# A gated linear attention with two expert layers on one core: two elementwise sums placed on GpSimd, the order ahead of the first wide update rewritten, two key rows of the first pair copied by VectorE

### What is the reference?

```python
mag = np.sqrt(a_re * a_re + a_im * a_im)
scale = np.minimum(mag, 0.999) / (mag + 1e-06)
new_re = ar * S_re - ai * S_im          # ar, ai: a_re, a_im times scale
new_im = ar * S_im + ai * S_re
S_re, S_im = new_re + k v, new_im
y[t] = q[t] @ S_re
```

### What was edited?

It moves the instruction of `sums` and that of `half_sums` to POOL for all pairs but the first ones (pairs 2 to 15 for `sums`, 1 to 15 for `half_sums`); `half_sums` goes there as soon as `phase` is done (semaphore `phase_set`), `sums` after `update(t, 2)` is done. On DVE the order within a stage is changed: the first scores are taken out ahead of the second half of `first_queries`; `decay` goes ahead of `half_angle`, which is cut in two parts with `double(t, 1)` between them; `update(t, 1)` goes ahead of `level_scores(t, 1)`, which now follows `phase`; `magnitude` is cut in three parts set around `double(t, 5)` and `update(t, 5)`. On ACT `angle` moves behind `repeat_decay` and `decay_wide`, and the squares are computed a stage later (for pair t+2). On PE scores number 2 go ahead of `increments`. Ahead of stage 0, DVE copies the key rows 0 and 1 of pair 0 out of PSUM in place of ACT, and ACT no longer computes squares(2) there.

```diff
@@ -177,7 +177,7 @@
...
             squared rooted z_done h_done angle n_done cs_done turn_out r_twice r_wide y_out act_step
-            summed den_done r_done half_done phase_in phi_done rotated updated evacuated states dve_step
+            summed phase_set den_done r_done half_done phase_in phi_done rotated updated evacuated states dve_step
             scored last_out turned inc_done y_filled tri_set zeros_set zeros_out
...
@@ -203,9 +203,10 @@
...
 
+        by_vector = lambda kind, u, f: u == 0 and (kind == "r" or (kind == "k" and f < 2))
         turn_outs, count = [], 0
-        for kind, u, _ in fill_order:
-            count += kind != "phase" and (kind, u) != ("r", 0)
+        for kind, u, f in fill_order:
+            count += kind != "phase" and not by_vector(kind, u, f)
             turn_outs.append(count)
...
@@ -455,11 +456,9 @@
...
             step(act.activation(lg, m2, ACT.Ln, bias=bias[:, 0:1]))
-            rows_out("k", KT[0], 0, 0)
             settle()
...
             act.activation(w0, lg, ACT.Exp, scale=-0.5)
-            rows_out("k", KT[0], 0, 1)
             root_squared(1)
...
@@ -467,7 +466,6 @@
...
             reciprocals(1)
-            squares(2)
             for t in STAGES[2:]:
...
@@ -477,12 +475,13 @@
...
                     act.preload_act_table_set("trig_and_small")
-                    angle(t + 1)
                     repeat_decay(t + 1)
...
                     decay_wide(t - 1)
+                if live(t + 1):
+                    angle(t + 1)
                 if t == LAST:
...
@@ -494,8 +493,8 @@
...
                         rows_out("r", RT[(t + 1) % 2], t + 1, f)
-                if live(t + 3):
-                    squares(t + 3)
+                if live(t + 2):
+                    squares(t + 2)
                 if live(t + 2):
...
@@ -538,6 +537,24 @@
...
 
+            def half_sums(u):
+                S = by_chunk(sg)
+                pool.wait_ge(s["phase_set"], u)
+                pool.wait_ge(s["turned"], fill_no["phase", u - 1, 1] + 1)
+                pool.tensor_tensor(pt, S[:, :, 0:4:2], S[:, :, 1:4:2], ALU.add).then_inc(s["phase_in"], 1)
+
+            def sums(u):
+                pool.wait_ge(s["squared"], u + 1)
+                pool.wait_ge(s["den_done"], u)
+                pool.tensor_tensor(m2, sx, sy, ALU.add).then_inc(s["summed"], 1)
+
+            for t in STAGES[2:]:
+                if live(t + 1):
+                    half_sums(t + 1)
+                if live(t + 2):
+                    pool.wait_ge(s["updated"], update_no(t, 4))
+                    sums(t + 2)
+
         @block.vector
...
@@ -574,6 +591,20 @@
...
 
+            def less_squared(u):
+                dve.wait_ge(s["rooted"], u + 1)
+                parts_done.append(step(tt(c0, m2, s2, ALU.subtract)))
+
+            def over_root():
+                settle(parts_done[-1])
+                parts_done.append(step(tt(c0, c0, w0, ALU.mult)))
+
+            def whole_magnitude(u):
+                settle(parts_done[-1])
+                step(stt(out=mag, in0=c0, scalar=0.5, in1=s0, op0=ALU.mult, op1=ALU.add))
+                settle()
+                tt(den, mag, ax[u % 2], ALU.add).then_inc(s["den_done"], 1)
+
             def residue(u, h=None):
...
@@ -585,6 +616,14 @@
...
 
+            def scaled_half(u):
+                settle(residue_done[-1])
+                half_scaled.append(step(stt(out=z1, in0=z1, scalar=-2.0, in1=z0, op0=ALU.add, op1=ALU.mult)))
+
+            def times_im(u):
+                settle(half_scaled[-1])
+                tt(tn, z1, raw["im"][u % 2][:, :], ALU.mult).then_inc(s["half_done"], 1)
+
             def decay(u):
...
@@ -593,7 +632,10 @@
...
                 dve.wait_ge(first_of("angle", h), u + 1)
-                turned_done.append(step(tt(of_head(sg, h), of_head(side, h), of_head(al, h), ALU.mult)))
+                if u:
+                    tt(sg, side, al, ALU.mult).then_inc(s["phase_set"], 1)
+                else:
+                    turned_done.append(step(tt(of_head(sg, h), of_head(side, h), of_head(al, h), ALU.mult)))
 
...
@@ -623,11 +665,11 @@
...
 
-            def first_rows_out(f):
+            def first_rows_out(f, name="r"):
                 h, c = divmod(3 * f, NC)
-                n = fill_no["r", 0, f]
+                n = fill_no[name, 0, f]
                 dve.wait_ge(s["turned"], n + 1)
-                dve.tensor_copy(RT[0][0:R2, h, c * P:(c + 3) * P], turn[0:R2, n % 2, 0:3 * P]).then_inc(s["r_copied"], 1)
+                dve.tensor_copy((RT if name == "r" else KT)[0][0:R2, h, c * P:(c + 3) * P], turn[0:R2, n % 2, 0:3 * P]).then_inc(s["r_copied"], 1)
 
...
@@ -635,7 +677,7 @@
...
 
-            e_done, residue_done, turned_done = {}, [], []
+            e_done, residue_done, turned_done, half_scaled, parts_done = {}, [], [], [], []
 
...
@@ -746,8 +788,10 @@
...
             first_rotate(Qr, raw["q"], 1)
+            for f in both:
+                first_rows_out(f, "k")
             magnitude(1)
-            dve.wait_ge(s["r_copied"], 4)
+            dve.wait_ge(s["r_copied"], 6)
             for t in STAGES[2:]:
...
@@ -757,8 +801,8 @@
...
                     first_queries(t, 0)
+                    first_scores(t, 0)
                     first_queries(t, 1)
-                    first_scores(t, 0)
                     first_scores(t, 1)
...
@@ -786,17 +830,18 @@
...
                     residue(t + 1)
-                    half_angle(t + 1)
                     decay(t + 1)
-                if t == 0:
-                    sums(2)
+                    scaled_half(t + 1)
                 if L:
                     double(t, 1)
-                    level_scores(t, 1)
+                if A2:
+                    times_im(t + 1)
+                if L:
                     update(t, 1)
...
                     phase(t + 1)
-                    half_sums(t + 1)
+                if L:
+                    level_scores(t, 1)
                 if Y:
...
@@ -818,12 +863,15 @@
...
                 if A1:
-                    magnitude(t + 2)
+                    less_squared(t + 2)
                 if L:
                     double(t, 5)
+                if A1:
+                    over_root()
+                if L:
                     update(t, 5)
-                if live(t + 3):
-                    sums(t + 3)
+                if A1:
+                    whole_magnitude(t + 2)
 
...
@@ -833,8 +881,8 @@
...
                         pe.wait_ge(s["phi_done_0" if (u, f) == (0, 0) else "phi_done"], u + 1)
-                    elif (kind, u) == ("r", 0):
-                        pe.wait_ge(s["r_copied"], f + 1)
+                    elif by_vector(kind, u, f):
+                        pe.wait_ge(s["r_copied"], f + (1 if kind == "r" else 5))
                     else:
...
@@ -964,6 +1012,8 @@
...
                 pe.wait_ge(s["turn_out"], turn_outs[fill_no["q", 0, 2 * h + 1]])
+                if h == 0:
+                    pe.wait_ge(s["r_copied"], 6)
                 scores(0, 0, (h,))
...
@@ -984,11 +1034,11 @@
...
                     last_scores(2)
+                elif L:
+                    pe.wait_ge(s["updated"], update_no(t, 2))
+                    scores(t, 2)
                 if Y:
                     increments(t - 1)
-                if L and t < LAST:
-                    pe.wait_ge(s["updated"], update_no(t, 2))
-                    scores(t, 2)
                 if t == 0:
...
                 if t == LAST:

```

### What did one profiled run look like?

How to read it: one execution, slowest core, us unless ns; L and a number is a source line. 1 busy time by engine, 2 the same in 40 slices (tenths; PEclk the granted TensorE clock), 3 DMA queues, 4 the chain that set the end, 5 groups by cost and what they waited for, 6 DMA issues and landing times.

```text
span 1303.2 us, 28918 instructions
## 1 busy us (share of the span) xinstructions
PE 1239.5 (95%) x12184; PEld 1082.7 (83%) x12184; DVE 709.6 (54%) x1037; ACT 661.0 (51%) x1236; POOL 177.4 (14%) x163
## 2 busy tenths in 40 slices
PE   6899999999999999999999999999999999999997
PEld 5788888888888888888888888888887899999996
DVE  6999999999999987512112111121123533344442
ACT  8888888888888856122221212212222444444443
POOL 1000000000000000111231412314134111111111
PEclk9999999999999998999999999999999999999999
DMA  7125666655565435300020100000003333344443
GB/s 139 38 56 154 168 185 185 186 157 153 165 167 156 130 104 201 133 25 1 7 44 1 42 8 7 19 1 25 1 7 91 90 113 121 139 140 137 137 143 118
DMA packets 198690, 126.85 MB, mean 97 GB/s; under 512 B 159388, under 2 KB 178627, under 8 KB 198576
## 3 DMA queue, kind: packets, MB, share of 16 engines
q1 hardware_dynamic: 192656, 115.43, 30.3%
q0 software_dynamic: 4352, 9.47, 2.0%
q10 hardware_dynamic: 1568, 0.30, 0.1%
HBM read 73.04 MB, written 53.70 MB: 97 GB/s over the span
## 4 chain that ended last, share of the span: by engine, by line
PE 59%; DMA 0%; issue 0%; POOL 0%; ACT 0%; DVE 0%; POOLq 0%; ACTq 0%
PE m_a L1558 12%; PE m_x L1572 12%; PE m_b L1558 11%; PE e_y L1705 10%; PE e_h L1696 10%; PE m_tr L1593 1%; PE e_tr L1666 1%; PE m_tr L1586 1%; PE m_tr L1579 1%; PE m_x L1671 0%; PE m_a L1603 0%; DMA xs_scratch<-x2s,pos 0%; DMA xe<-xs_scratch 0%; POOL xs_scratch L1351 0%; PE e_tr L1680 0%
## 5 line engine op out<-in xcount | busy, mean ns | idle before, releaser
L1464 DVE TENSOR_TENSOR pr<-asb,m_b 128x512 f32<-128x512 f32 x72 | 49.6, 688 | 333.4 <-ACT asb L1274 333.4
L1274 ACT COPY asb<-m_a 128x512 f32<-128x512 f32 x72 | 42.3, 588 | 345.1 <-PE m_b L1558 345.1
L901 PE MATMUL score<-QK 96*64 96x32 f32 x5376 | 183.7, 225 | 12.3 <-DVE QK L636 4.8
L901 PEld LDWEIGHTS score<-QK 96*64 96x64 f32 x5376 | 171.6, 139 | 27.2 <-DVE QK L636 8.0
L1363 POOL TENSOR_TENSOR pl<-pr,ph 128x512 fp32r<-128x512 f32 x71 | 91.4, 1288 | 332.5 <-ACT ph L1280 332.5
L666 DVE TENSOR_TENSOR QK<-QK,E 96x1536 f32<-96x1536 f32 x75 | 131.6, 1755 | 2.4 <-PE score L901 2.4
L1527 DVE SCALAR_TENSOR_TENSOR hl<-e_h,hh 128x512 fp32r<-128x512 f32 x64 | 44.3, 692 | 147.7 <-ACT hh L1317 147.7
L1696 PE MATMUL e_h<-xeh,early 128*128 128x512 f32 x384 | 119.8, 390 | 0.2 <-DVE xel L1518 0.2
L861 PE MATMUL turn<-msk,arena 128*96 128x128 f32 x576 | 85.4, 283 | 25.0 <-ACT QK L389 12.6
L861 PEld LDWEIGHTS turn<-msk,arena 128*96 128x96 f32 x576 | 56.2, 126 | 43.4 <-ACT QK L389 19.3
L1572 PE MATMUL m_x<-ph,WH 128*128 128x512 f32 x216 | 88.3, 409 | 0.6 <-POOL pl L1363 0.6
(11 more groups left out here) (245 smaller groups left out, 2844.4 us busy)
## 6 DMA issues: line engine op xcount, KB each, us to landing
xs_scratch<-zeros SPq DMA_DIRECT2D x12, 3072.0 KB, 11.3
raw<-w SPq DMA_DIRECT2D x19, 1536.0 KB, 6.9
xe<-xs_scratch SPq DMA_DIRECT2D x8, 768.0 KB
arena<-a_re SPq DMA_DIRECT2D x32, 144.0 KB, 2.7
arena<-k SPq DMA_DIRECT2D x32, 144.0 KB, 2.8
arena<-q SPq DMA_DIRECT2D x32, 144.0 KB, 3.0
vB<-v SPq DMA_DIRECT2D x64, 72.0 KB, 2.7
x_scratch<-y_sb SPq DMA_DIRECT2D x32, 144.0 KB, 2.9
```

The lines of the kernel that those rows point to most:

```text
L901: last = pe.matmul(score[n % 2][CH * g:CH * g + CH, a * HALF:(a + 1) * HALF], KT[i][0:R2, h, c * CH:(c + 1) * CH], x, start=True, stop=True)
L1274: act.copy(asb[:, n % 2, :], ap_[n % 2][:, 0:TW]).then_inc(s["a_out"], 1)
L1464: dve.tensor_tensor(pr[:, n % 2, :], asb[:, n % 2, :], bp_[n % 2][:, 0:TW], ALU.mult).then_inc(s["prod_done"], 1)
```

### How fast was the old version?

| | us |
|---|---|
| runs | 1306.67, 1304.51, 1306.30 (median 1306.3) |
| the profiled execution | 1304.98 |
| its span, first to last instruction | 1303.2 |
| PE busy in the span | 1239.5 (95%) |
| DVE busy | 709.6 (54%) |
| ACT busy | 661.0 (51%) |
| POOL busy | 177.4 (14%) |
| granted clock of PE, mean | 0.993 of full speed |

### Faster or slower?

The edit saved 0.88% of the run time.

The changed kernel takes 1295.01 us (median of 4 runs, 1293.55 to 1295.87) against 1305.57 for the kernel before: ratio 0.9912, 95% interval 0.9899 to 0.9925. So it is faster by about 10.6 us, where 1292.0 was forecast (1287.0 to 1299.5). The profiled execution took 1295.87 us with a span of 1294.0, 9.2 less than before.

The account below looks back on a forecast made before the run. DVE was taken to bound each stage, PE's end chain 0.17 us behind. Gains (start 0.67, stage 0 1.10, stages 1 to 12 9.96, then 0.66, 0.73, 0.14) gave 13.3 us off 1304.98: 1291.7, stated as 1292.0, range 1287 to 1299.5.

Parts of the forecast that it names:

- What bounds a stage: Middle stage of the recurrence: DVE is the bound, PE's end chain 0.17 us behind; the stage goes from 29.90 to 29.00.
- DVE's 1.65 us: Time DVE's list loses in a stage; `reduced` moves only 0.73, and some 0.75 turns into waits on PE.
- the chain behind it: From `reduced` to the next `first_keys`, through ACT, then PE's transposes and scores: 13.08 us, left unchanged.
- Start: Ahead of stage 0: with DVE copying key rows 0 and 1, `first_keys` gains 0.67 us.
- Stage 0: No scan, lasts 30.40 us: PE's scores 3 start 0.93 earlier, with 0.17 at the end a gain of 1.10.
- Stages 13 and 14: Late stages of the recurrence, before 29.79 and 29.34 us: gains of 0.66 and 0.73 us.
- The two nearer rivals: Stage shrinks less than `reduced`'s 0.73: 1296 to 1300, chance 0.19; chain behind `reduced` looser: 1282 to 1288, chance 0.09.
- The turns: ACT's results needed by `reduced`: ready at offset 15.8, 0.3 us early, the thinnest margin; if late, part of a rival.
- The lock of 0.07: POOL's `sums` delays DVE's `double(t, 3)`, with two SBUF inputs, by 0.07 us ahead of `reduced`.
- Stages 1 to 12: Twelve like stages of the recurrence: 0.90 less 0.07, so 0.83 us each, 9.96 together.
- The last stage: Stage 15: scores 2 no longer wait for the evacuation behind both query updates, a gain of 0.14 us.
- The slower rival: POOL's sums lock out DVE's two-SBUF-input work, costing 1.70 us a stage ahead of `reduced`: about 1317, chance 0.08.

Follow-up runs that it names:

- e4: The changed kernel with `half_sums` alone put back on DVE behind `phase`: 1311.7 us (one run).
- s8: The changed kernel with `half_sums` back on DVE and each transfer of zeros cut in halves: 1297.21 us (one run).
- s5: The changed kernel, zeros in halves, with `reduced` ahead of `double(t, 3)` on DVE and ACT's two key row copies ahead of the second exponential: 1291.48 us.
- e1: The changed kernel taken once more, with a bounds check added to one load near the end: 1295.99 us.
- s1: The kernel before the change with only the transfers of zeros cut in halves: 1305.49 us.
- e3: The changed kernel with POOL's 128x576 sum released one update later, to run beside rotate rather than the scan: 1423.11 us (one run).
- s2: The kernel before the change with the two sums on POOL, zeros in halves and nothing moved: 1330.38 us (one run).
- e6: The changed kernel with each 3 MB transfer of zeros cut in halves at two places of the stage: 1291.67 us.
- s4: The changed kernel, zeros in halves, with scores 2 behind the increments on PE as before the change: 1298.55 us (one run).

### Why was the prediction right, and where it was off?

- **What bounds a stage**: right. `reduced` moved by 0.72 (0.73 in the sum), the end of the stage by the 0.17 on top, the rest of DVE's 1.65 us became waits. e4 and s8 confirm the step by undoing it: DVE had idle time, and still the 0.39 us ahead of `reduced` came out in full. What I said of the chain behind it was half right: it starts at `reduced`, but it is ACT's list that fills it (s5). The waits fell otherwise than I said: 0.28 us before `first_keys` (0.4 forecast) and 0.31 before update 5.
- **The parts**: `half_sums` 0.39 in the sum, 0.40 measured. Start 0.67, measured 0.61. Stage 0 1.10, measured 1.08. Stages 13 and 14 0.66 and 0.73, measured 0.76 and 0.79. Of the parts put at nothing, scores 2 behind the increments costs 0.43: I had counted on the move, but given it no price of its own.
- **The two nearer rivals** did not come about. The turns were not late: ACT had them ready at offset 15.69 (15.8 in the sum), and DVE has no wait ahead of `reduced`. Nor did DVE's whole 1.65 us come out. One reading of mine was loose: the stages start 29.3 to 30.4 us apart, not 29.8 to 30.4, as the 29.34 in the earlier trace rows shows; the sum used the right figure.
- **POOL**: the prices of 1.44 and 0.6 us were 1.41 and 0.59. The lock of 0.07 was 0.03. The places were read rightly, and that DVE's instructions with one input in PSUM are not shut out, of which the trace of before had 0.48 us of overlap, holds for the masked copy and the scan.
- **The step that was mis-sized** is the sum's twelve like stages, "Stages 1 to 12: 0.83 each, 9.96": they gave 7.18. Nine of them gave 8.03 together, 0.89 each; the other three took 91.14 us where they had taken 90.29. That is 4.08 us more than three quiet stages, lost to PE's 'issue' idle times behind the zeros and a clock lowered once. The rows for it were there, two 'issue' idle times of 0.69 and 0.47 us in two of the longer stages, and I took these stages as noise. Without these idle times (zeros in halves) the kernel took 1291.67 us, against the 1292.0 forecast. With them the measured 1295.01 lies 3 us above the forecast, inside the range.
- **The last stage**, +0.14 in the sum, was -0.93 in the profiled execution and 0.00 in e1. The 0.14 came in neither, and the 0.93 is a matter of the execution: I had not asked what PE does at a wait set by the weights. It stands idle there, and in some executions its clock is at 0.50 for the last increments, with the old order too (s1). The mean clock of the stretch was 0.90 before and after; only its place differed.
- **The slower rival**, 1317 us from a lock of 1.7 us on the path, named the right mechanism and was far too cheap where it was brought about: 1423 us in e3, 1330 in s2. It left out that POOL's instruction is held up too, that ACT waits for it, and what PE's clock then takes.

### What carries over to other kernels?

Give GpSimd an elementwise sum only beside VectorE instructions with one input in PSUM, and pin it there with a semaphore: its price is in its place, not in its length, and it goes both ways. When a stage repeats and some repetitions are longer, look for PE's "issue" idle times and for the large transfer ahead of them before you extrapolate one stage; a shorter stage can bring idle times that the longer one had not. And where an engine reaches a wait earlier that another sets, ask what its clock does in the gap.

### What did the runs show of the hardware that was not expected?

- A GpSimd sum of 1.41 us took 2.54 to 3.7 us when issued into VectorE instructions with two SBUF inputs, while these took 1.20 us more.
- Behind transfers of 3 MB of zeros PE stood for 0.5 to 1.7 us, most likely for a 16 KB instruction fetch. With the transfers in halves no such idle time is left in four kernels (e6, s1, s2, s4), and one of 0.26 to 0.82 us in stage 10 of the five others.
- Idle time on PE cost more than itself where the granted clock fell behind it. In e3, 1.99 us without work stand in a stage of 31.46 us, and 3.05 us in a stage of 40.50 us, whose mean clock was 0.71.
